# Scales of token tiles and weights by matmuls with a matrix of ones instead of GpSimd's cross-partition maximum

## The diff under test

The maximum across partitions goes away as an operation. For a token tile, TensorE multiplies a 128x128 matrix of ones with the column of per-partition maxima, which puts their sum on every partition of a PSUM column. VectorE takes the exponent of that sum (`HSHIFT` and the lower bounds are moved by 2^7 to fit it). For a weight, TensorE turns the column of maxima into a row, VectorE takes the maximum of the row into a column that is otherwise zero, and TensorE spreads it with the ones. These matmuls stand at fixed places of PE's order: for a token tile ahead of tile 0, after output block 2 of tiles 0 to 6 (block 0 of tile 7), and after output block 1 of a tile of layer 2. PE waits there for VectorE's maxima. The maxima of weight 1's chunks, an absolute sum on ScalarE before, are taken by VectorE with `dve_weight_max`. `ident` moves to a tile of its own, and the filler matmuls ahead of tile 0 fall from 32 to 16 + 8.

```diff
@@ -58,7 +57,7 @@
 BANK = 512
 TOP = 2.0 ** 14
-HSHIFT = 2.0 ** -24
+HSHIFT = 2.0 ** -17
 EXPONENT = 0x7F800000
...
@@ -133,6 +131,9 @@
         used[0] = KC * TILE1
         act1 = [sb("act1", [P, TILE1])[:, :], carve(xs_words, TILE1)]
         gs1 = sb("gs1", [P, 2, TILE1])
+        ones = sb("ones", [P, P])
+        ident = sb("ident", [P, P])
+        w_top = sb("w_top", [P, 4])
         used[0] = 0
...
@@ -141,14 +142,16 @@
         out_sb = carve(region[1], TILE2 // P, DM)
         w_max = sb("w_max", [P, 4, WCH + 1])
-        w_scl = sb("w_scl", [P, 4, 4])
-        WALL, WEXP, WSCALE, WREC = range(4)
-        x_scl = sb("x_scl", [P, 9])
-        XMAX, XALL, XEXP, XREC, XSCALE, HINV, YINV, GSCL, YNOW = range(9)
+        w_scl = sb("w_scl", [P, 4, 3])
+        WEXP, WSCALE, WREC = range(3)
+        x_scl = sb("x_scl", [P, 8])
+        XMAX, XEXP, XREC, XSCALE, HINV, YINV, GSCL, YNOW = range(8)
         psum = ctx.enter_context(nc.psum_tensor("psum", [P, 8, BANK], F32))
         h_bank1, y_bank1 = [0, 1], [2, 3]
         s_bank, pt_bank, o_bank = [4, 5], 6, 7
+        total = psum[:, o_bank, BANK - 1:BANK]
+        w_bank = [psum[:, b, :] for b in (y_bank1[0], y_bank1[0], o_bank, o_bank)]
         h_bank2, y_bank2 = [0, 1, 4, 5], [2, 3, 6, 7]
...
@@ -490,9 +495,11 @@
                               ALU.max).then_inc(w_max_done, 1)
         def dve_weight_scale(dve, i):
+            dve.wait_ge(w_turned, i + 1)
+            dve.tensor_reduce(w_top[0:1, i:i + 1], w_bank[i][0:1, 0:P], AX.X, ALU.max).then_inc(w_row_max, 1)
             dve.wait_ge(w_all_max, i + 1)
-            top, power, scale, inv = (w_scl[:, i, n:n + 1] for n in (WALL, WEXP, WSCALE, WREC))
-            dve.tensor_scalar(power.bitcast(I32), top.bitcast(I32), EXPONENT, None,
+            power, scale, inv = (w_scl[:, i, n:n + 1] for n in (WEXP, WSCALE, WREC))
+            dve.tensor_scalar(power.bitcast(I32), w_bank[i][:, P:P + 1].bitcast(I32), EXPONENT, None,
                               ALU.bitwise_and).then_inc(w_scale_steps, 1)
             dve.wait_ge(w_scale_steps, 3 * i + 1)
...
@@ -501,13 +508,6 @@
             dve.wait_ge(w_scale_steps, 3 * i + 2)
             dve.reciprocal(scale, inv).then_inc(w_scale_steps, 1)
-        def act_weight_sum(act, i, c):
-
-
-            act.wait_ge(w_in[c], 16 * i + 16)
-            act.activation(chunk(region[i], c), chunk(stages[i], c), ACT.Abs,
-                           accum_out=w_max[:, i, c:c + 1]).then_inc(w_chunk_max, 1)
...
@@ -517,10 +517,18 @@
             dve.wait_ge(w_scaled, WCH * i + c + 1)
             dve.tensor_copy(half_words(i, 0, c), chunk(stages[i], c)).then_inc(w_hi, 1)
-        def pool_weight_all_max(pool, i):
-            pool.wait_ge(w_max_done, i + 1)
-            pool.partition_all_reduce(w_scl[:, i, WALL:WALL + 1], w_max[:, i, WCH:WCH + 1], P,
-                                      MAX_ALL).then_inc(w_all_max, 1)
+        def pe_weight_turn(pe, i):
+            pe.wait_ge(w_max_done, i + 1)
+            pe.transpose(w_bank[i][0:1, 0:P], w_max[:, i, WCH:WCH + 1], ident[:, :]).then_inc(w_turned, 1)
+
+        def pe_weight_spread(pe, i):
+            pe.wait_ge(w_row_max, i + 1)
+            pe.matmul(w_bank[i][:, P:P + 1], ones[:, :], w_top[:, i:i + 1], start=True,
+                      stop=True).then_inc(w_all_max, 1)
+
+        def pe_x_total(pe, n):
+            pe.wait_ge(x_max, n + 1)
+            pe.matmul(total, ones[:, :], x_col(XMAX), start=True, stop=True).then_inc(x_all_max, 1)
         def pool_weight_lo(pool, i, c):
             pool.wait_ge(w_hi, WCH * i + c + 1)
...
@@ -531,6 +539,8 @@
         TOP_AT, SCALE_AT, SCALED_AT, HI_AT, LO_AT = WCH, WCH + 1, WCH + 2, WCH + 3, WCH + 4
         def dve_weight_at(dve, i, place):
+            if place < WCH:
+                dve_weight_max(dve, i, place)
             if place == TOP_AT:
                 dve_weight_top(dve, i)
             if place == SCALE_AT:
@@ -539,8 +549,6 @@
                 dve_weight_hi(dve, i, place - HI_AT)
         def act_weight_at(act, i, place):
-            if place < WCH:
-                act_weight_sum(act, i, place)
             if 0 <= place - SCALED_AT < WCH:
                 act_weight_scaled(act, i, place - SCALED_AT)
...
@@ -562,10 +570,10 @@
             dve.tensor_reduce(x_col(XMAX), src, AX.XY, ALU.max,
                               apply_absolute_value=True).then_inc(x_max, 1)
             dve.wait_ge(x_all_max, n + 1)
-            dve.tensor_scalar(x_col(XEXP).bitcast(I32), x_col(XALL).bitcast(I32), EXPONENT, None,
+            dve.tensor_scalar(x_col(XEXP).bitcast(I32), total.bitcast(I32), EXPONENT, None,
                               ALU.bitwise_and).then_inc(x_scale_steps, 1)
             dve.wait_ge(x_scale_steps, NSCALE * n + 1)
-            dve.tensor_scalar(x_col(XREC), x_col(XEXP), 2.0 ** -60 if layer == 0 else 2.0 ** -7,
+            dve.tensor_scalar(x_col(XREC), x_col(XEXP), 2.0 ** -53 if layer == 0 else 1.0,
                               1.0 / TOP, ALU.max, ALU.mult).then_inc(x_scale_steps, 1)
             dve.wait_ge(x_scale_steps, NSCALE * n + 2)
             dve.reciprocal(x_col(XSCALE), x_col(XREC)).then_inc(x_scale_steps, 1)
...
@@ -583,12 +591,6 @@
                 dve.wait_ge(x_hi, 2 * n + j + 1)
                 dve.scalar_tensor_tensor(out=xs[:, 1, cs], in0=src[:, cs], scalar=x_col(XSCALE),
                                          in1=xs[:, 0, cs], op0=ALU.mult, op1=ALU.subtract).then_inc(xs_ready, 1)
-
-        def pool_split(pool, n):
-
-            pool.wait_ge(x_max, n + 1)
-            pool.sem_inc(x_max_seen, 1)
-            pool.partition_all_reduce(x_col(XALL), x_col(XMAX), P, MAX_ALL).then_inc(x_all_max, 1)
         PARTS = [(0, 0), (0, 1), (1, 0)]
...
@@ -798,34 +800,62 @@
             pe_keep_warm(pe, WARM_START)
             for k in range(START + V_LAG):
                 slot_pe(pe, 0, k, START, first=True)
-
-            pe_keep_warm(pe, WARM_SPLIT)
-
-            def tile(t, attention, first=False):
+                if k == SCALE_SLOT:
+                    pe.wait_ge(ones_set, 1)
+                    pe_weight_turn(pe, 0)
+                    pe_keep_warm(pe, WARM_SLOT)
+                    pe_weight_spread(pe, 0)
+
+            pe_keep_warm(pe, WARM_SPLIT // 2)
+            pe.wait_ge(o_used, START)
+            pe_x_total(pe, 0)
+            pe_keep_warm(pe, WARM_SPLIT // 4)
+
+            def tile(t, attention, weight=None, before=None, next_after=2, fresh=False):
                 for f in range(FC):
-                    pe_hidden(pe, 0, t, t, f, first)
+                    pe_hidden(pe, 0, t, t, f, fresh)
                     for k, half in slots_in(attention, f):
                         slot_pe(pe, 2 * t + 4, k, SEG, half)
+                    if weight is not None and f == TOP_AT:
+                        pe_weight_turn(pe, weight)
+                    if weight is not None and f == SCALE_AT:
+                        pe_weight_spread(pe, weight)
                 for d in range(KC):
-                    pe_out1(pe, t, d, attention, first)
-
-            tile(0, True, True)
+                    pe_out1(pe, t, d, attention, fresh)
+                    if before is not None and d == 1:
+                        pe_weight_turn(pe, before)
+                        pe_weight_spread(pe, before)
+                        pe.wait_ge(w_scale_steps, 3 * before + 1)
+                    if d == next_after:
+                        if attention:
+                            pe.wait_ge(o_used, STEPS * (2 * t + 6))
+                        pe_x_total(pe, t + 1)
+
+            tile(0, True, weight=1, fresh=True)
             with pe.Fori(1, ATT_TILES) as t:
                 tile(t, True)
-            with pe.Fori(ATT_TILES, NT1) as t:
-                tile(t, False)
-
-            def tile2(t, first):
+            tile(ATT_TILES, False, before=2)
+            tile(NT1 - 1, False, next_after=0)
+
+            def tile2(t, first=False, last=False):
                 for f in range(FC):
                     pe_hidden(pe, 1, t + NT1, t, f, first)
+                    if first and f == 0:
+                        pe_weight_turn(pe, 3)
+                    if first and f == 1:
+                        pe_weight_spread(pe, 3)
+                        pe.wait_ge(w_scale_steps, 3 * 3 + 1)
                 if first:
                     pe.wait_ge(y_used, Y1 + 1)
                 for o in range(OB):
                     pe_out2(pe, t, o, first)
-
-            tile2(0, True)
-            with pe.Fori(1, NT2) as t:
-                tile2(t, False)
+                    if o == 1 and not last:
+                        pe_x_total(pe, t + NT1 + 1)
+
+            tile2(0, first=True)
+            with pe.Fori(1, NT2 - 1) as t:
+                tile2(t)
+            tile2(NT2 - 1, last=True)
         @block.vector
         def _(dve):
...
@@ -834,6 +864,7 @@
                 dve.memset(k_bd[other, :, h, :], 0.0)
                 dve.memset(k_pool[other, :, h, :], 0.0)
```

(20 more changed lines are left out.)

## The computation

```python
# attention: local band (|i-j| < 4) plus attention over rows averaged in fours
out_up = repeat(softmax(scale * q_d @ k_d.T) @ v_d, 4)
out_local = softmax(where(abs(i - j) < 4, scale * q @ k.T, -1e9)) @ v
x = (out_up + out_local).transpose(0, 2, 1, 3).reshape(2304, 512)

h = x @ moe_w_in                      # 512 x 2048
x = (h / (1 + exp(-h))) @ moe_w_out   # 2048 x 512
h = x @ moe2_w_in
g = where(h > 0, h, exp(min(h, 0)) - 1)
return g @ moe2_w_out                 # float32, 2304 x 512
```

## The kernel as it stood

| quantity | value |
|---|---|
| timed runs, median | 1043.22 us |
| profiled execution, span | 1042.0 us |
| PE busy | 931.0 us (89%) |
| DVE busy | 605.2 us (58%) |
| ACT busy | 418.4 us (40%) |
| POOL busy | 180.2 us (17%) |
| chain that ended last, by engine | PE 69%, DVE 16%, issue 11%, POOL 2% |
| L591, `partition_all_reduce` of a token tile | 14 times, 367 ns each |
| L522, `partition_all_reduce` of a weight | 4 times, 364 ns each |
| L508, ACT's absolute sum of a chunk of weight 1 | 8 times, 1051 ns each, and 195 ns to read the sum |
| L484, DVE's maximum of a chunk of another weight | 24 times, 1212 ns each |

### One profiled run, no edit

One profiled execution on the slowest core, in us unless ns is written; L12 is line 12 of the kernel. 1 busy time (PEld: TensorE's weight loads), 2 busy tenths in 40 slices (PEclk: granted clock), 3 DMA queues, 4 the chain that ended last, 5 costly groups with the idle time before them and its releaser, 6 DMA issues.

```text
span 1042.0 us, 17790 instructions
## 1 busy us (share of the span) xinstructions
PE 931.0 (89%) x6117; PEld 636.9 (61%) x6117; DVE 605.2 (58%) x1350; ACT 418.4 (40%) x1203; POOL 180.2 (17%) x189
## 2 busy tenths in 40 slices
PE   4847668899898998999969987789999999999998
PEld 2636456688686786877857765444645545454553
DVE  4876568484674845838536874881744717255350
ACT  2453465172361632615504440550614417062350
POOL 3344237121210311212100340420000000000000
PEclk9777889999899999999989998999999999999999
DMA  6413311011010110100040012000000000000000
GB/s 196 139 50 114 96 43 36 12 48 36 23 46 23 57 35 23 46 23 23 0 161 2 1 57 104 1 1 28 4 20 11 10 20 0 20 10 10 20 0 30
DMA packets 16517, 41.18 MB, mean 40 GB/s; under 512 B 2048, under 2 KB 2048, under 8 KB 16480
## 3 DMA queue, kind: packets, MB, share of 16 engines
q1 hardware_dynamic: 16480, 40.72, 12.2%
HBM read 36.00 MB, written 4.72 MB: 39 GB/s over the span
## 4 chain that ended last, share of the span: by engine, by line
PE 69%; DVE 16%; issue 11%; POOL 2%; ACT 1%; DMA 1%; DVEq 0%; POOLq 0%; SPq 0%; ACTq 0%
PE psum L611 31%; PE psum L710 18%; PE psum L662 11%; PE psum L274 3%; PE psum L235 2%; DVE g_words L648 2%; DVE region L518 2%; DVE region L697 1%; PE psum L253 1%; DVE w_max L484 1%; PE psum L224 1%; DVE x_scl L562 1%; DVE xs_words L582 1%; PE psum L269 1%; DVE g_words L313 1%
## 5 line engine op out<-in xcount | busy, mean ns | idle before, releaser
L611 PE MATMUL psum<-xs_words,region 128*128 128x288 f16 (+1 forms) x2688 | 408.2, 311 | 53.8 <-DVE xs_words L584 32.3
L611 PEld LDWEIGHTS psum<-xs_words,region 128*128 128x128 f16 x2688 | 266.1, 100 | 183.6 <-DVE xs_words L584 37.2
L662 PE MATMUL psum<-g_words,region 128*128 128x288 f16 x1536 | 201.3, 287 | 7.0 <-DVE x_all L673 7.0
L710 PE MATMUL psum<-region,g_words 128*128 128x512 f16 x864 | 187.5, 379 | 0.0
L662 PEld LDWEIGHTS psum<-g_words,region 128*128 128x128 f16 x1536 | 150.0, 98 | 45.1 <-DVE x_all L673 7.3
L710 PEld LDWEIGHTS psum<-region,g_words 128*128 128x128 f16 x864 | 84.6, 98 | 101.3
L691 DVE TENSOR_SCALAR region<-region 128x384 f32<-128x384 f32 x96 | 36.4, 379 | 143.4 <-ACT region L682 143.4
L621 ACT ACTIVATE act<-psum,x_scl 128x288 f32<-128x288 f32 x64 | 32.1, 501 | 178.3 <-PE psum L611 178.2
L356 POOL TENSOR_TENSOR prob<-prob,stat 96x408 f32<-96x408 f32 (+1 forms) x80 | 62.5, 782 | 223.4 <-DVE stat L349 216.3
L682 ACT ACTIVATE region<-psum,x_scl 128x384 f32<-128x384 f32 x96 | 55.6, 579 | 84.5 <-PE psum L611 84.5
L719 ACT ACTIVATE region<-psum,x_scl 128x512 f32<-128x512 f32 x18 | 12.4, 687 | 163.5 <-PE psum L710 163.5
(11 more groups left out here) (69 smaller groups left out, 948.5 us busy)
## 6 DMA issues: line engine op xcount, KB each, us to landing
region<-in_w_in SPq DMA_DIRECT2D x16, 512.0 KB, 8.1
region<-in_w_out SPq DMA_DIRECT2D x16, 512.0 KB, 6.9
region<-in_v_win SPq DMA_DIRECT2D x16, 306.0 KB
region<-in_k_t SPq DMA_DIRECT2D x32, 145.5 KB, 3.3
region<-in_q_t SPq DMA_DIRECT2D x16, 288.0 KB, 3.1
region<-in_v_rows SPq DMA_DIRECT2D x32, 144.0 KB
out<-region SPq DMA_DIRECT2D x18, 256.0 KB, 2.0
```

Of the source, the lines that this page charges most:

```text
L611: mm = pe.matmul(dst, w[:, a, f // FG, c, P * (f % FG):P * (f % FG) + P], xs[:, b, c, :], start=(c == 0 and (a, b) == (0, 0)), stop=(c == ...
L662: mm = pe.matmul(dst, w_out1_parts[:, a, d, f, :], g1[:, b, f, :], start=(f == 0 and (a, b) == (0, 0)), stop=(f == FC - 1 and (a, b) == PA ...
L710: mm = pe.matmul(dst, g2[:, b, f, P * o:P * o + P], w_out2_parts[:, a, f, :], start=(f == 0 and (a, b) == (0, 0)), stop=(f == FC - 1 and ( ...
```

## On the chip

Faster: a run takes 4.1% less time than it did.

The changed kernel took 1000.43 us (median of four runs, 998.99 to 1001.92), the kernel before 1043.78 us (four runs). The ratio is 0.9585, with a 95% interval of 0.9571 to 0.9600. The profiled execution took 1001.54 us, with a span of 999.7 us. The forecast was 1003 us, between 990 and 1015.

A forecast was written before the change was run, and what follows sets the result against it. TensorE was taken to bound the kernel, standing idle for a scale where the change acts. From 1043.2 us, about 49 us of gains and 9 us of costs gave about 1003 us, between 990 and 1015.

The forecast's parts named there:

- The splits: TensorE's waits for split halves, 32.3 us, nearly all go, since a split starting some 6 us earlier ends in time.
- The half microsecond for an answer: In a split, a matmul with ones should answer VectorE's maximum in about half a microsecond.
- The clock: The granted clock, below full where TensorE restarts after gaps, should give back some 4 us more.
- The start: Weight 0's wait for its maximum, 6.6 us, sits where TensorE has nothing else; about 5.5 us gained.
- Tile 0: Eight chunk maxima of 1.2 us on busy VectorE stretch it some 3 us beyond the gain from weight 1's shorter wait.
- The matmuls: The float32 matmuls with ones cost TensorE about 3 us in all.
- The stops for weights 2 and 3: TensorE's own stops, with VectorE held until hidden block 1 at the start of layer 2, cost another 3 us.
- The entry of layer 2: TensorE's single wait of 7.0 us there goes nearly entirely.
- The risk: TensorE stops in order at 18 places for VectorE's maxima, 5 us each: 90 us, about 1085 us; slower had chance 0.02.

## Review

### Why the prediction was right

**The main cause.** GpSimd's `partition_all_reduce` takes 0.37 us, but behind ordinary GpSimd operations it starts about 6 us after its input is ready, and in two places 9.6 and 11.1 us. The kernel before alternates the two kinds in the start, in tiles 0 to 5, ahead of layer 2 and in its first tile. In nine of the 14 splits VectorE therefore waited 6.3 us or more, and behind eight of these nine TensorE stood still. With the call left on GpSimd and only preceded by a spare one on unused data in eight splits, the kernel before fell from 1045.62 to 995.59 us, with tiles 1 to 5 at 312.1 us (342.3 before, 312.8 in the changed kernel). So what brought the gain is that no changeover lies between a tile's maximum and its scale any more. That the answer now comes from TensorE, by a matmul with ones, isn't what brought it: that is only one way out. What GpSimd does in a changeover no trace shows. The Trainium skill, "GPSIMD Engine Reference", section "2.1 Instruction dispatch", says that the first call of a freshly loaded kernel on GpSimd pays about 6 us without a visible instruction, beside the lookup that every instruction pays. The traces agree in size and look: 47.6 us for eight spare calls, 5.95 us each, shown as "issue" and not as busy time. But here it is paid at every alternation, and not only at a first call.

**The splits: right.** The forecast counted TensorE's 32.3 us of stops for split halves and 7.0 us at the entry of layer 2, as a wait that precedes the maximum and isn't its work. The stops for split halves fell to 2.6 us, and ahead of the 14 token-tile matmuls with ones TensorE stood idle for 0.0 us. The half microsecond for an answer was near too: in the split for tile 3 VectorE waits 0.70 us. In layer 2 nothing was to be gained, as forecast, though not each maximum came quickly there: in its first tile VectorE waited 6.87 us for it, in slack.

**The clock: right in kind, too small.** The forecast gave 4 us for a fuller granted clock. Tiles 1 to 5 had 22.2 us of stops for split halves (ten, of 1.3 to 6.8 us) and became 29.5 us shorter. The other 7.3 us lie in TensorE's own busy time, which fell by 7.9 us (319.7 to 311.8) as the granted clock rose from 0.97 to 1.00, with 0.7 us of new matmuls already paid from it.

**The start: right in kind, with a third gain that wasn't forecast.** About 11 us were forecast for it, 5.5 us from the scale of weight 0 and 5.8 us from TensorE's stop for the first split; 14.6 us were gained. Some 4 us came from something that the forecast didn't see. In the kernel before, the first `affine_select` of GpSimd stood 8.42 us idle; in the changed program 0.24 us. With one `partition_all_reduce` put at the end of the changed program it stood 7.83 us idle again, and tile 0 began at 100.3 us instead of 96.7 us (97.7 and 94.8 us in two other kernels with the same start, so 2.6 to 5.5 us). That leaves about 11 us for the two causes that were forecast. The spare call alone, with no change to weight 0, brought 5.0 us of it (111.3 to 106.3 us), of which up to 1.2 us may be its first `affine_select`, which came that much earlier.

**Tile 0: right.** The forecast was that eight chunk maxima of 1.2 us on a busy VectorE stretch the tile by 3 us beyond what the shorter wait for weight 1's scale gives back. The tile went from 87.6 to 88.8 us, or by 2.6 us without the stops for split halves at its two ends (3.0 us before, 1.6 us after). With the maxima given back to ScalarE in the changed kernel it was 85.0 us, and the time fell from 1000.43 to 996.45 us.

**The matmuls: right.** They were put at 3 us for TensorE. A later tile of layer 2, which has one more of them and nothing else changed, went from 62.28 to 62.42 us, so 0.14 us each, 2 us for 14. The stops for weights 2 and 3 were put at another 3 us: tile 6 is 1.7 us longer than in the kernel with the spare call (48.8 against 47.0 us), and the first tile of layer 2 is 1.0 us longer than in the kernel before (76.04 against 75.01 us).

**The entry of layer 2: wrong.** This is the step that failed: the forecast counted the 7.0 us of TensorE's stop there as gained and set nothing against them, as if the wait that went had held up nothing else. The 7.0 us came back, but a stop of 12.3 us took their place, and tile 7 grew from 60.5 to 61.3 us. The 7 us changeover had also held back GpSimd's eight subtractions for the low halves of weight 2, until four of VectorE's eight casts were done and the others under way, at 2.49 us for four. Without it GpSimd starts at once, and four casts take 6.35 us and four more 9.75 us, so that VectorE reaches the first gate 14.9 us after the start of tile 7, where it had been 2.2 us. With the subtractions held back by one wait and nothing else changed, tile 7 took 53.8 us and the kernel 992.70 us.

The casts and the subtractions in the kernel before, from the timelines of VectorE and GpSimd (tile 7 starts at 591.58 us):

```profile
586.64 2.49 DVE L518 CAST region<-region 128x1024 f16<-128x1024 f32 x4
...
589.47 2.49 DVE L518 CAST region<-region 128x1024 f16<-128x1024 f32 x4
```

```profile
589.94 19.92 POOL L527 TENSOR_TENSOR region<-region 128x1024 f16<-128x1024 f32 x8 [7.16 <-DVE region L518]
```

The subtractions in the changed kernel, and TensorE's stop (tile 7 starts at 546.95 us, the casts at 545.08 us):

```profile
545.84 19.96 POOL L535 TENSOR_TENSOR region<-region 128x1024 f16<-128x1024 f32 x8 [63.12 <-DVE region L518]
```

```profile
562.37 1.86 PE L613 MATMUL psum<-xs_words,region 128*128 128x288 f16 x7 [12.32 <-DVE gs L640]
```

The Trainium skill, "SBUF — State Buffer", section "Who interferes with whom", says that a VectorE cast in a two-port mode and a GpSimd operation exclude each other for a whole instruction, the one that comes second waiting. The traces agree with the waiting: a cast of 0.62 us takes 2.44 us beside subtractions of about 2.5 us each (19.96 us for eight). In which mode the casts ran they don't show.

**The risk: it came true at the weights only.** The forecast named TensorE stopping in its order for VectorE's maxima as the strongest way to end slower, at 5 us for each of 18 places. It stopped for the maxima of three of the four weights, 9.1 us in all, 6.4 us of it in tile 0, and another 2.5 us where it spreads a weight's maximum, but for none of the 14 token tiles, since there VectorE has its maximum before TensorE reaches the place.

The misses nearly cancel: 7 to 8 us lost at tile 7, against some 3 us more than forecast from the start and as much from the clock. That 1003 us came so near to 1000.4 us is partly luck; the main terms of the sum, the stops for split halves above all, were right.

### What to carry to other kernels

When an operation of under half a microsecond is waited for over six, ask what kind of operation its engine did just before. The price may be that of the changeover, and a spare call made early pays it off the path without moving any work to another engine. Count the way back too, and look at what that delay was holding apart: when it goes, the next piece of the same engine starts earlier and may collide with work that had been undisturbed. A long wait of an engine that isn't the bottleneck is no loss; VectorE's rose from 71.0 to 94.4 us while the kernel gained 43 us.

### What the hardware showed that was not expected

- A program that holds a `partition_all_reduce`, even one that runs only at 656.8 us, delays the first `affine_select` at its head: 8.42, 7.15 and 7.83 us idle in the kernel before, the one with spare calls and the one with a call at its end, and 0.24 us without.
- The changeover costs both ways: about 6 us ahead of the call, 6.7 to 7.5 us ahead of the next ordinary operation in the kernel before.
- The two longest waits of the kernel before (11.49 us and 10.00 us) fall where a weight is being loaded. In this view of stretches of the kernel before, the last two numbers are the DMA engines' busy share and GB/s:

```profile
326.40:333.00 6.60, 6.46 (x53) 4.92 (x51) 0.04 (x2) 0.00 (x0) 0.38 (x1) 1.00 0.00 0
...
528.00:539.00 11.00, 6.34 (x52) 4.82 (x50) 0.00 (x0) 0.00 (x0) 0.01 (x1) 1.00 0.94 375
623.50:633.00 9.50, 8.07 (x66) 6.21 (x64) 0.00 (x0) 0.00 (x0) 0.00 (x0) 1.00 0.89 360
```

  The first stretch is a wait of 6.55 us with idle DMA engines, the others have them 94% and 89% busy. With the spare calls, the changeovers of these two splits fell ahead of the loads, with the DMA engines at 0.00, and took 5.93 and 5.76 us. That fits, but that the load is what stretches the changeover wasn't tried by itself.
